# Delta-rule heads, then an MLP and eight experts on one core: base level, squares, weights and solved matrix moved to other engines

## The edit

The base level's mask is taken from the matrix nA in SBUF on VectorE, without the product `base` on TensorE. GpSimd multiplies the right-hand side R by the weights `coef` (`weigh`), makes those weights, folds the squares of k twice before VectorE sums them, and clears the state US. ScalarE copies the solved matrix T1 (`solution`) where VectorE had scaled it. T of level 2 is turned by VectorE where TensorE had made it by a second product. `start` of the next chunk is split around the last level; the fillers (`keep_on`) in the heads are gone, and two of four stay ahead of the experts. In the MLP's first block the weights are split into high and low parts at other slices (`SPLIT`). VectorE's `inverse` is the first half of the old `coefs`.

```diff
-    cols = [j == i, -1.0 * (j < i), j > i]
-    for s in [1] + LEVELS:
+    cols = [j == i, -1.0 * (j < i), j > i, (i // 2 == j // 2) & (j < i)]
+    for s in LEVELS:
...
+    def coefs(eng, n, b):
+
+        eng.wait_ge(scale_step, 3 * n + 2)
+        eng.tensor_tensor(brinv[:], kinv[:], beta[:, b], ALU.mult).then_inc(scale_step, 1)
+        eng.wait_ge(scale_step, 3 * n + 3)
+        eng.tensor_tensor(coef[:, b], kinv[:], brinv[:], ALU.mult).then_inc(coef_done, 1)
...
+            if not I(n, 1):
+                for step in range(2):
+                    half = D >> step + 1
+                    pool.wait_ge(ksq_done, 3 * n - 1 + step)
+                    pool.tensor_tensor(ksq[:, :, 0:half], ksq[:, :, 0:half], ksq[:, :, half:2*half], ALU.add).then_inc(ksq_done, 1)
...
+        def weigh(m, b, h):
+            if h == 0: pool.wait_ge(lo_done[1], min(NCH, m + 2) * 2)
+            pool.wait_ge(r_done[h], m + 1)
+            pool.tensor_tensor(R[h][:], R[h][:], coef[:, b, units(h)].unsqueeze(2).to_broadcast([128, HP, D]), ALU.mult).then_inc(rs_done, 1)
...
+        pool.wait_ge(lo_done[1], 2)
+        coefs(pool, 1, 1)
         scales(1, 1)
+        for h in range(2):
+            pool.memset(US[h][:, 0], 0.0).then_inc(us_clear, 1)
         values(0, 0, 0)
         values(1, 1, 0)
+        for h in range(2):
+            pool.memset(US[h][:, 1:NBUF, 1], 0.0).then_inc(us_clear, 1)
...
+                for h in range(2): weigh(n - 1, (b - 1) % NBUF, h)
+                if left(n, 1): values(n + 1, *at(b, rnd, 1))
             if left(n, 2): square(n + 2, *at(b, rnd, 2))
             if left(n, 1):
                 for h in range(2): low(n + 1, 1 - par, h)
             if left(n, 2):
+                pool.wait_ge(lo_done[1], n * 2 + 4)
+                coefs(pool, n + 2, at(b, rnd, 2)[0])
                 scales(n + 2, at(b, rnd, 2)[0])
-                values(n + 2, *at(b, rnd, 2))
         iterations(pool, body)
-        pool.wait_ge(lo_done[1], NCH * 2)
+        for h in range(2): weigh(NCH - 1, (NCH - 1) % NBUF, h)
...
+        def solution(m, h):
+            act.wait_ge(c_mm[h], m + 1)
+            act.wait_ge(u_mm[h], m)
+            act.activation(T1[h][:], pa[h], ACT.Copy).then_inc(t1_done[h], 1)
...
+                if chain: solution(m, h)
             for h in range(2): tt_copy(n, 0, h)
...
-                tt_copy(n, 2, h); t_copy(n, 2, h)
+                tt_copy(n, 2, h)
...
-            dve.wait_ge(ksq_done, n + 1)
-            dve.tensor_reduce(kss[:], ksq[:], AX.X, ALU.add).then_inc(kss_done, 1)
-        def coefs(n, b):
+            dve.wait_ge(ksq_done, 1 if I(n, 1) else 3 * n + 1)
+            dve.tensor_reduce(kss[:], ksq[:, :, 0:D if I(n, 1) else D // 4], AX.X, ALU.add).then_inc(kss_done, 1)
...
-            dve.wait_ge(b_mm[h], n + 1)
+            dve.wait_ge(a_done[h], n * 2 + 2)
             if I(n, 1): dve.wait_ge(v_preset, 2)
-            dve.copy_predicated(V[h][:, 0], mask(0), whole(h)).then_inc(v0_done[h], 1)
+            dve.copy_predicated(T0[h][:], mask(0), nA[h][:]).then_inc(v0_done[h], 1)
             dve.wait_ge(v0_done[h], n + 1)
-            dve.transpose(T0[h][:], V[h][:, 0]).then_inc(t0_done, 1)
+            dve.transpose(V[h][:, 0], T0[h][:]).then_inc(t0_done, 1)
...
-        def scaled(n, b, h):
-            dve.wait_ge(c_mm[h], n + 1)
-            dve.wait_ge(u_mm[h], n)
-            dve.tensor_tensor(T1[h][:], pa[h], coef[:, b, units(h)].unsqueeze(2).to_broadcast([128, HP, C]), ALU.mult).then_inc(t1_done[h], 1)
...
                     rhs(m, bm, h)
-                    scaled(m, bm, h)
                 grow(n, 0, h)
-            if not chain: coefs(1, 1)
-            elif more:
+                if not chain and h == 0: inverse(1)
+            if chain and more:
                 for q in range(2): matrix(n + 1, nb, 0, q)
...
+            if left(n, 2): square_sums(n + 2)
+            if chain and I(n, 2): dve.wait_ge(us_clear, 4)
             if chain: state(m, bm, 0)
-            for h in range(2): grow(n, 3, h)
+            for h in range(2):
+                turn(n, 2, h)
+                grow(n, 3, h)
             if chain: state(m, bm, 1)
             if not more: next(late)
-            if left(n, 2): square_sums(n + 2)
+            if more: start(n + 1, 0)
             for h in range(2): grow(n, 4, h)
-            if not chain:
-                for h in range(2):
-                    dve.memset(US[h][:, 0], 0.0).then_inc(us_clear, 1)
-                    dve.memset(US[h][GAP, 1:NBUF, 1], 0.0).then_inc(us_clear, 1)
-            if more:
-                for h in range(2): start(n + 1, h)
-            if left(n, 2): coefs(n + 2, at(b, rnd, 2)[0])
+            if more: start(n + 1, 1)
+            if left(n, 2): inverse(n + 2)
             for h in range(2): residue(n, h)
...
-            elif l <= 2:
-                pe.wait_ge(turn_done[h], n * 2 + l)
-                if l == 2: pe.wait_ge(t1_done[h], n)
+            elif l <= 3:
+                pe.wait_ge(turn_done[h], n * 3 + l)
+                if l == 3: pe.wait_ge(t1_done[h], n)
             else:
-                pe.wait_ge(t_cp[h], n * (NL - 2) + l - 2)
+                pe.wait_ge(t_cp[h], n * (NL - 3) + l - 3)
             old = T0[h] if l == 0 else T[h]
             blocks(pb[h], old, V[h][:, l + 1]).then_inc(tt_mm[h], 1)
-            if l > 1: blocks(pa[h], V[h][:, l + 1], old).then_inc(t_mm[h], 1)
+            if l > 2: blocks(pa[h], V[h][:, l + 1], old).then_inc(t_mm[h], 1)
...
-        pe.wait_ge(hl_clear, 1)
-        keep_on(vps[:, 0], 12)
         for h in range(2):
             for q in range(2): gram(0, 0, 0, h, q)
-        pe.wait_ge(const16, 1)
-        for h in range(2):
-            base(0, 0, h)
-            if h == 0: keep_on(vps[:, 1], 4)
         def body(n, b, rnd, par):
             m, bm = n - 1, (b - 1) % NBUF
             nb, nr = at(b, rnd, 1)
             chain = not I(n, 1); more = left(n, 1)
-            if chain and I(n, 2): pe.wait_ge(us_clear, 4)
+            if chain and I(n, 2): pe.wait_ge(us_clear, 2)
             for h in range(2):
                 if chain:
-                    if m == h == 0: keep_on(chn[0], 8)
                     chain_ks(m, bm, h)
-                    if m == h == 0: keep_on(chn[1], 10)
                     newton_c(m, h)
                 level_p(n, par, 0, h)
...
-            if more: base(n + 1, 1 - par, 0)
-            else: next(late)
+            if not more: next(late)
             level_t(n, 3, 0)
...
+SPLIT = {0: 3, 2: 4, 4: 5, 5: 6, 6: 7, 7: 8}
...
-            if b == 0 and f + 3 < WPART - 1: weight_high(f + 3)
+            if b == 0 and f in SPLIT: weight_high(SPLIT[f])
...
-            if I(n, 1): keep_on(4)
+            if I(n, 1): keep_on(2)
```

More of the change, by code:

```diff
@@ L71, in mask @@
     def mask(l): return cst[:, (3+l)*C:(4+l)*C].bitcast(U32).unsqueeze(1).to_broadcast([128, HP, C])
-    eye16 = sb("eye16", [128, C], F16); nid16 = sb("nid16", [128, 128], F16)
+    nid16 = sb("nid16", [128, 128], F16)
     kvraw = place("kvraw", [128, NBUF, 2, NP, D], Map.XT); kraw = kvraw[:, :, 0]; vraw = kvraw[:, :, 1]; beta = sb("beta", [128, NBUF, NP])
@@ L97, in attention @@
     gp_mm = sem2("gp_mm"); bank_read = sem2("bank_read"); a_done = sem2("a_done"); cm_done = sem("cm_done"); hi_done = sem2("hi_done"); lo_done = sem2("lo_done")
-    b_mm = sem2("b_mm"); v0_done = sem2("v0_done"); t0_done = sem("t0_done"); turn_done = sem2("turn_done")
+    v0_done = sem2("v0_done"); t0_done = sem("t0_done"); turn_done = sem2("turn_done")
     p_mm = sem2("p_mm"); v_done = sem2("v_done"); tt_mm = sem2("tt_mm"); t_mm = sem2("t_mm"); tt_cp = sem2("tt_cp"); t_cp = sem2("t_cp")
     e_mm = sem2("e_mm"); e_cp = sem2("e_cp"); c_mm = sem2("c_mm"); t1_done = sem2("t1_done")
-    ks_mm = sem2("ks_mm"); r_done = sem2("r_done"); u_mm = sem2("u_mm"); u_cp = sem2("u_cp"); s_mm = sem2("s_mm"); s_done = sem2("s_done"); y_mm = sem2("y_mm");
+    ks_mm = sem2("ks_mm"); r_done = sem2("r_done"); rs_done = sem("rs_done"); u_mm = sem2("u_mm"); u_cp = sem2("u_cp"); s_mm = sem2("s_mm"); s_done = sem2("s_done"); y_mm = sem2("y_mm");
     y_out = sem2("y_out")
@@ L219, in low @@
                 elif h == 1: pool.wait_ge(lo_done[0], n * 2 + 2)
-                elif left(n, 1): pool.wait_ge(ksq_done, n + 2)
+                elif left(n, 1): pool.wait_ge(ksq_done, 3 * n + 4)
                 else: pool.wait_ge(vn_done, n + 1)
                 pool.tensor_tensor(HL[h][par][rows[g], 1, :, g], nA[h][rows[g]], HL[h][par][rows[g], 0, :, g], ALU.subtract).then_inc(lo_done[h], 1)
+        def weigh(m, b, h):
+            if h == 0: pool.wait_ge(lo_done[1], min(NCH, m + 2) * 2)
+            pool.wait_ge(r_done[h], m + 1)
+            pool.tensor_tensor(R[h][:], R[h][:], coef[:, b, units(h)].unsqueeze(2).to_broadcast([128, HP, D]), ALU.mult).then_inc(rs_done, 1)
         for h in range(2): clear(h, 0)
@@ L259, in t_copy @@
         def t_copy(n, l, h):
-            act.wait_ge(t_mm[h], n * (NL - 2) + l - 1)
```

(67 more changed lines are left out.)

## What the kernel has to compute

```python
def _attn_ref(q, k, v, beta):                    # q, k, v: 4 x 8 x 768 x 48
    k_n = k / (np.linalg.norm(k, axis=-1, keepdims=True) + 1e-06)
    state = np.zeros((B, H, D, D))
    for t in range(S):
        y[:, :, t] = einsum('bhd,bhde->bhe', q[:, :, t], state)
        v_old = einsum('bhde,bhd->bhe', state, k_n[:, :, t])
        state = state + beta[:, :, t] * einsum('bhd,bhe->bhde', k_n[:, :, t], v[:, :, t] - v_old)
...
x = attn_out.transpose(0, 2, 1, 3).reshape(3072, 384)
# MLP: RMS norm, silu(xn @ w_gate) * (xn @ w_val) @ w_out, with 384 x 1536 weights
# experts: argmax of x @ w_gate picks one of 8; relu(x @ w1[e]) @ w2[e], 384 x 1024, times two gates
```

## Where the time went without the edit

| what | value |
|---|---|
| median of three runs | 1114.08 us |
| the profiled execution | 1107.77 us, span 1105.9 us |
| busy, share of the span: TensorE / weight load | 95% / 85% |
| VectorE / ScalarE / GpSimd | 56% / 37% / 35% |
| mean granted TensorE clock | 0.981 |
| chain that ended last, by engine | PE 78%, DVE 13%, issue 4%, DMA 2% |

### Profiler output for the unedited kernel

The page is one execution under the profiler, slowest core; times in us unless marked ns, Lnnn a source line. Parts: engine busy times, 40 slices in busy tenths (PEclk is TensorE's granted clock), DMA queues, the critical chain, the costliest instruction groups (busy, mean ns, idle before and its releaser), DMA issues.

```text
span 1105.9 us, 29208 instructions
## 1 busy us (share of the span) xinstructions
PE 1055.1 (95%) x12666; PEld 935.1 (85%) x12666; DVE 621.5 (56%) x1144; ACT 406.0 (37%) x680; POOL 383.8 (35%) x322
## 2 busy tenths in 40 slices
PE   7899999999899999999999999999989999999996
PEld 5688888888788788888888888887979999999995
DVE  7899998999765525426235235253524455444521
ACT  5456655555544422222213213222322333323310
POOL 7334433432221321431422422324333444344521
PEclk8999999999899999999999999999989999999998
DMA  7233333343325103000100000000044452344100
GB/s 200 60 76 84 90 83 78 88 101 100 103 74 154 57 15 143 22 8 29 29 30 8 22 29 1 1 29 1 22 167 124 161 160 90 94 140 164 53 16 28
DMA packets 41832, 81.14 MB, mean 73 GB/s; under 512 B 9455, under 2 KB 29695, under 8 KB 41688
## 3 DMA queue, kind: packets, MB, share of 16 engines
q1 hardware_dynamic: 36840, 68.62, 21.0%
q0 software_dynamic: 4864, 10.65, 3.5%
HBM read 65.07 MB, written 15.58 MB: 73 GB/s over the span
## 4 chain that ended last, share of the span: by engine, by line
PE 78%; DVE 13%; issue 4%; DMA 2%; POOL 1%; ACT 1%; SPq 0%; DVEq 0%; POOLq 0%
PE gps L1124 12%; PE vps L1124 12%; PE ops L1226 12%; PE vps L1237 11%; PE ops L1140 11%; DVE V L349 3%; PE vps L435 2%; PE ops L525 2%; DVE KQ L337 2%; PE gps L449 2%; PE ops L1161 2%; PE vps L439 2%; DVE T L354 2%; PE ops L508 1%; PE ops L435 1%
## 5 line engine op out<-in xcount | busy, mean ns | idle before, releaser
L830 POOL TENSOR_TENSOR hl<-hf,hh 128x512 fp32r<-128x512 f32 x62 | 81.0, 1306 | 267.2 <-ACT hh L908 267.2
L1124 PE MATMUL gps<-XT,WG 128*128 128x512 f32 x648 | 162.7, 395 | 1.6 <-POOL XT L819 1.6
L1124 PE MATMUL vps<-XT,WG 128*128 128x512 f32 x648 | 158.9, 390 | 0.2 <-DVE xt L957 0.2
L1124 PEld LDWEIGHTS vps<-XT,WG 128*128 128x128 f32 x648 | 121.5, 188 | 25.8 <-DVE hf L1050 0.6
L1124 PEld LDWEIGHTS gps<-XT,WG 128*128 128x128 f32 x648 | 119.5, 188 | 24.9 <-POOL XT L819 1.7
L1046 DVE TENSOR_TENSOR gs<-gps,sig 128x512 f32<-128x512 f32 x72 | 49.7, 690 | 149.7 <-ACT sig L901 149.6
L258 ACT ACTIVATE Tt<-vps 128x512 f16<-128x512 f32 x120 | 71.4, 596 | 125.3 <-PE vps L435 122.5
L1105 DVE SCALAR_TENSOR_TENSOR h2l<-vps,h2h 128x480 fp32r<-128x480 f32 x64 | 42.0, 656 | 110.9 <-ACT h2h L940 110.9
L1140 PE MATMUL ops<-WO,hh 128*128 128x400 f32 x480 | 97.8, 345 | 2.2 <-POOL hl L830 2.2
L1140 PEld LDWEIGHTS ops<-WO,hh 128*128 128x128 f32 x480 | 87.9, 188 | 8.0 <-POOL hl L830 3.6
L940 ACT ACTIVATE h2h<-vps 128x480 fp32r<-128x480 f32 x64 | 36.4, 569 | 154.3 <-PE vps L1237 154.2
(11 more groups left out here) (184 smaller groups left out, 2061.8 us busy)
## 6 DMA issues: line engine op xcount, KB each, us to landing
raw<-in_w_experts SPq DMA_DIRECT2D x32, 768.0 KB, 6.9
kvraw<-in_k SPq DMA_DIRECT2D x24, 192.0 KB, 2.4
kvraw<-in_v SPq DMA_DIRECT2D x24, 192.0 KB, 2.5
x<-Y SPq DMA_DIRECT2D x48, 96.0 KB, 2.3
xr<-x SPq DMA_DIRECT2D x24, 192.0 KB, 2.4
KQ<-in_k_feat SPq DMA_DIRECT2D x22, 192.0 KB, 3.1
KQ<-in_q_feat SPq DMA_DIRECT2D x22, 192.0 KB, 3.6
x<-yo SPq DMA_DIRECT2D x5, 768.0 KB, 3.5
```

The source lines that it names most:

```text
L830: pool.tensor_tensor(low(n), hf[:, f % 2], high(n), ALU.subtract).then_inc(hl_done, 1)
L1124: mm = pe.matmul(out, WG[:, f // 4, 2 * lo + which, k*512+(f%4)*128:k*512+(f%4+1)*128], X[:, par, k], start=(k == 0 and i == 0), stop=(k = ...
```

## Measured

Run time went up by 2.0%.

After the change the kernel took 1131.34 us (1130.12 to 1138.71), against 1112.14 us for the kernel before on the same chips: a ratio of 1.0205, 95% interval 1.0167 to 1.0243 (the two medians alone give 1.0173). It is some 2% slower. The profiled execution has a span of 1130.1 us, 24.2 us over that of before, and a mean granted TensorE clock of 0.960 where it was 0.981.

What follows compares the result with a forecast made beforehand. The prediction took VectorE and TensorE together as the heads' bound, with the period following VectorE. It summed 10 us from 11 chunks, 5 and 2 us at the start and 1 us later to 18 us: 1096 us, between 1083 and 1109 us.

Steps and rivals of the forecast that it cites:

- Steady chunks: Heads, each of 11 chunks: about 0.9 us less per chunk, 10 us in all.
- the period should follow VectorE: Heads: TensorE loses 1.6 us and VectorE 0.9 us per chunk, so the period falls by VectorE's 0.9 us.
- cancel: VectorE, per chunk: two scalings removed (2 x 0.682 us) and two transposes added (2 x 0.707 us) balance out.
- two bounds: Heads: VectorE (24.38 us busy) and TensorE (23.87 us) together bound a chunk of 25.26 us.
- Start: Start of the heads: 5 us from clears and fillers leaving the chain, plus 2 us in the first chunk.
- The clears and fillers of the second chunk: Start: VectorE's state clears and two TensorE fillers leave the chain, counted as 5 us of 8.5 us.
- The 2 us for the first chunk: Start: 2 us less because the first chunk's base products and fillers go.
- fits into its idle time: GpSimd in the heads: its extra work of some 4 us a chunk costs no time.
- a late weighing in each chunk: Rival: GpSimd weighs R late, each chunk's solution waits some 2 us more, time near 1127 us; slower had chance 0.08.
- MLP and experts: After the heads: the later weight split and the two fillers ahead of the experts, put at 1 us less.

## Review

### Why the prediction was wrong

The main cause of the loss is the turn of T at level 2 on VectorE: it makes TensorE wait in every chunk and its clock fall. With that part alone undone the kernel took 1113.33 us instead of 1131.34 us, 18.0 us less. The second cause is GpSimd's order at the end of the heads: with the low halves of the MLP's first weights alone put ahead of the last weighing, it took 1124.33 us, 7.0 us less. With both undone it took 1106.25 us (ratio to before 0.9929 to 1.0003), so no net loss is left.

- **Steady chunks: forecast 0.9 us less in each, measured 13.1 us more over the eight between the 2nd and the 10th. This is the step that failed:** "the period should follow VectorE", whose work would fall by 0.9 us. Busy time was taken for the path. The size of VectorE's saving was right (the row sum went from 0.93 to 0.35 us, and two products of 0.17 us went), and its busy time fell from 184.46 to 181.03 us in eight chunks. But I had let the two scalings taken away and the two transposes added "cancel", though they stand at different places. The scalings went from the chunk's beginning; the transposes came into a run of VectorE that was already on the chain of waits, between the masked copies of level 2 and those of level 3, and the row sum and a base level were drawn ahead into the same run. That run went from 6.7 to 12.1 us, and TensorE's wait for the masked copies from 9.9 to 21.2 us in 200 us, with one wait of 1.9 us in nearly every chunk. In two chunks without a fall of the clock, 0.5 us were saved ahead of that run and 1.3 us lost from it on.
- **The clock, which the prediction left out.** In these chunks TensorE was at half clock for 30.7 us instead of 3.4 us. When products of no use were put where it waits, and nothing else was changed, the eight chunks became 3.4 to 6.5 us shorter (201.43 us, against 204.87 to 207.90 us in three traces without them), with the clock at 0.98 instead of 0.93. The longer order alone is worth some 4 us of the 13.1 us: in those three traces seven of the eight chunks without a fall of the clock took 24.7 to 24.8 us, and 24.28 us on average with the turn undone. The rest went with the clock; that the clock costs time is shown by the added products, its exact share is an estimate from these chunks. The Trainium skill ("TensorE: Matmul & The Clock Gate", "What's actually happening") says that a hardware monitor sets the array's clock by how busy it has lately been. The trace agrees in direction: each of the seven falls came within 2 us of the end of the wait of 1.6 to 1.9 us that the change had brought. In the last two chunks the clock was at half for 17.1 us instead of 10.2 us, and they took 3.0 us more; with the turn undone they took 58.2 us, as before.
- **What the moved work was worth.** Even with the turn undone, VectorE was busy 11.2 us less in eight chunks than before and TensorE 6.5 us less, and the period was 24.28 us against 24.34 us (24.14 us in the seven of these chunks that had no fall of the clock before). Two engines busy for 93 and 95% of the eight chunks were read as two bounds; the bound was the order in which each waits for the other. Moving one base level back behind the masked copies, with both causes undone, gave only 1.7 us, so what holds the period at 24 us is not settled.
- **Start: forecast 7 us less, measured 1.8 us less.** The clears and fillers of the second chunk were about rightly valued: the step from the first chunk's end to the second's fell by 5.9 us, where I had put 5 us for them. The 2 us for the first chunk had the wrong sign: it ended 4.1 us later, 2.1 us of which went with the turn undone (42.1 us instead of 44.2 us). About 1 us of the rest is VectorE's operation `nid`, which took 1.81 us instead of 0.85 us: it ran beside GpSimd's clears of the state, which the change had put there, and ended 0.08 us behind them in all seven traces with the clears on GpSimd. The clears were thus not free for VectorE, though no run moved them back. What is left was not isolated. It is not the lost fillers: with 22 of them put back the kernel took 1133.56 us, no faster, and the first chunk ended at 44.7 us.
- **GpSimd: "fits into its idle time" held within the chunks and failed at the end.** The rival that I named, a late weighing in each chunk, did not come: with the weighing still on GpSimd and the turn undone, the period was that of before. That I had put its time at 1127 us, near the 1131.34 us measured, is chance. But the last weighing waits for the last chunk, and the MLP's first weights stood behind it in the queue: the MLP's first product came 15.2 us after the last Newton step instead of 7.1 us. With the order put back it was 8.45 us. The order was to be seen before the run, in the last lines of the change to GpSimd's program.
- **MLP and experts: forecast 1 us less, measured 1.7 us more** from the MLP's first product on. TensorE had little to do in the 15 us ahead of it and was at half clock when it began: its first nine products took 4.21 us, against 2.35 us before. In the one trace after the change in which the MLP began at full clock (both causes undone and the base level moved back) these nine products took 2.33 us and the stretch from the first of them to the end 774.1 us, 1.1 us less than before, so the forecast may hold where the clock does. The later split and the fewer fillers were not tried alone.

### What to carry to other kernels

Work taken off two busy engines shortens a staged loop only where it stands on the chain of waits, and work of the same length added at another place does not cancel it: follow the chain through one period and mark for each edit whether it lies inside. When TensorE loses work where it already waits, look at the granted clock too, since the wait can cost more than its own length. When an operation goes to the end of another engine's fixed order, look at what the next stage has queued behind it.

### What the runs showed of the hardware

- In the last chunk, where the MLP's first work is woven in, the length went with the time at half clock over five traces: 30.9 us with 6.8 us (before), 33.4 us with 10.2 us (the turn of level 2 undone), 34.5 us with 13.7 us (GpSimd's order at the end put back), 36.7 us with 17.1 us (the change), 41.3 us with 27.3 us (products of no use put where TensorE waits, in all chunks but this). That is (41.3 - 30.9) / (27.3 - 6.8) = 0.5 us for each us at half clock; the last chunks of the other three runs lie within 0.8 us of that line. A window of the changed kernel's last chunk shows TensorE busy for 16.83 of 17.10 us, VectorE for 6.67, ScalarE for 3.35 and GpSimd idle:

```profile
313.30:330.40 17.10, 16.83 (x220) 16.13 (x221) 6.67 (x15) 3.35 (x7) 0.00 (x0) 0.50 0.01 2
```

- A wait of under 2 us was followed by several us at half clock although TensorE was busy for some nine tenths of the chunk. What lets the clock fall in one chunk and not in the next was not settled: two chunks of the changed kernel with the same wait of 1.9 us took 24.8 us without a fall and 26.8 us with 6.8 us at half clock.
- Reading the base level from SBUF made the masked copy no faster: 0.679 us, and 0.669 us from PSUM before. GpSimd's busy time in eight chunks rose from 75.9 to 106.9 us, and VectorE's masked copies from PSUM did not slow down (0.676 us before, 0.668 us after).
- Two operations of VectorE that read only SBUF did take longer where GpSimd was at work. `nid` ended 0.08 us behind an operation of GpSimd in all eight traces: it took 0.85 us beside a square of k before, and 1.81 to 2.18 us beside the clears of the state in the seven others. The masked copy of the base level's first half took 0.97 to 1.05 us in eight of ten chunks with the turn of level 2 undone, where GpSimd's subtraction into `HL` had run for 0.66 to 0.74 us when it began. In the other two chunks the subtraction had run for only 0.2 us; there the copy took 0.68 us, and the subtraction 1.92 us instead of 1.16 us. In the changed kernel the copy met no work of GpSimd and took 0.67 to 0.69 us.
